# Routing stage rebuilt: a band loaded whole, split logits, ranks by a running sum, a cleared tile between scatters, sends spread over a slot

### What is the reference?

```python
# x (4, 3584, 192): causal convolution, 7 taps per head, softmax over the taps
w = np.exp(weight - weight.max(-1, keepdims=True)); w /= w.sum(-1, keepdims=True) + 1e-09
out = np.einsum('hk,bskhg->bshg', w, x_unf)            # 8 heads of 24 columns
x = out.reshape(14336, 192)
# first mixture: one of 8 experts for each token
logits = x @ w_gate; expert = argmax(logits); gate = softmax(logits)[expert]
x = gate * (relu(x @ w1[expert]) @ w2[expert])          # w1 192x1024, w2 1024x192
# second mixture: the best two of 8, with noise
noisy = x @ w_gate2 + log1p(exp(x @ w_noise)) * noise
out = sum over the best two of softmax weight * (relu(x @ w1b[e]) @ w2b[e])
```

### What was edited?

The band comes from DRAM as a matrix of tap weights; it is shifted, exponentiated (ScalarE), and multiplied with a mask and the inverse of the sum (VectorE), instead of being built in seven rounds. The logits are six products of rounded high and low parts (fp32r) in place of three in fp32, and their 64 lanes hold high and low gates, summed by VectorE. ScalarE takes over part of the convolution's output and the odd lanes. A running sum over a chunk's tiles (`tensor_tensor_scan`) replaces eight of nine rank products by one. All eight folds now stand between chunks. The first slot's rows of each mixture are padded ahead of the scatters, the tables are computed behind the first split of x, and the split of expert 0's weights moves into the chunk loop. GpSimd's `keep_pace` goes; after each scatter it clears a scratch tile of 128x128 and waits for that. In the first mixture its four sends are released one by one during the next slot.

```diff
+        pause = sb("pause", [P, P])
-FOLD_BEFORE_RANKS = {2: 4, 5: 5, 8: 6, 11: 7}
+FOLD_BEFORE_RANKS = {1: 0, 2: 1, 4: 2, 5: 3, 8: 4, 9: 5, 10: 6, 12: 7}
...
 # GpSimd, first stage
-                    keep_pace(c, t)
                     G.indirect_dma_start(rows_dram[0], ..., x_row[:, c % XROW, t, :], None).then_inc(scattered1[c % XROW], 16)
+                    link(G.memset(pause[:], 0.0))
...
 # GpSimd, sends of the first mixture
                     (y2_ready, s + 1),
                     (r_pos_ready, s + 1),
-                    (turns_over, s + 3),
...
+                        if (k, a) == (0, 0):
+                            until((y_ready[0], s + 1))
+                        if (k, a) == (0, 1):
+                            until((hl_ready[0], (s + 1) * PAIRS + 2))
+                        if (k, a) == (1, 0):
+                            until((hl_ready[0], (s + 1) * PAIRS + 4))
+                        if (k, a) == (1, 1):
+                            until((r_pos_ready, s + 2))
                         G.indirect_dma_start(rows_dram[1], ...)
...
 # ScalarE and VectorE, band
+                nc.scalar.activation(band[:, heads], band[:, heads], ACT.Exp).then_inc(band_exped, 1)
+                link(V.tensor_tensor(band_w[:, heads], bc(keep[:].unsqueeze(1), some), bc(tap_div[:, heads].unsqueeze(2), some), ALU.mult))
+                V.tensor_tensor(band[:, heads], band[:, heads], band_w[:, heads], ALU.mult).then_inc(band_ready, 1)
...
 # VectorE, lanes
-                V.tensor_copy(xt_odd[:], bank[5][:, 0:HALF]).then_inc(odd_ready, 1)
+                V.tensor_tensor(xl_even[:], bank[4][:, 0:HALF], xh_even[:], ALU.subtract).then_inc(even_split, 1)
+                V.tensor_tensor(xl_low[:], bank[6][:, 0:HALF], xh_low[:], ALU.subtract).then_inc(low_split, 1)
+                V.tensor_tensor(xl_odd[:], bank[5][:, 0:HALF], xh_odd[:], ALU.subtract).then_inc(odd_split, 1)
...
 # TensorE, logits (and the same for low and odd, then for the low parts xl_)
-                T.matmul(bank[7][:, 0:HALF], g1s[:, 0, :], xt_even[:], start=True, stop=False)
+                T.matmul(logits, g1s[:, 0, :], xh_even[:], start=True, stop=False)
...
 # TensorE, ranks
-                for j in range(CHUNK - 1):
-                    n = CHUNK - 1 - j
-                    T.matmul(bank[2][...], ones_b[0:TILE, 0:TILE], bc(c_mask[:, j:j + 1, :], [TILE, n, E]), start=False, stop=False)
                 T.matmul(ranks.rearrange("p (t e) -> p t e", e=E), ones_b[0:TILE, 0:TILE],
-                         bc(count1[:].unsqueeze(1), [TILE, CHUNK, E]), start=False, stop=True).then_inc(rank_done, 1)
+                         seen[:, :, 0:CHUNK].rearrange("p e t -> p t e"), start=False, stop=True).then_inc(rank_done, 1)
...
 # SyncE, first mixture
-                    sp_.wait_ge(pads_known[m], 1)
-                    pad(0)
                     sp_.wait_ge(due_ready, 1)
                     slot_scattered(0)
-                    sp_.wait_ge(padded[m], 16)
-                    load_rows(0)
+                load_rows(0)
+                sp_.wait_ge(rows_loaded[m], 16)
+                sp_.wait_ge(pads_known[m], 1)
+                pad(0)
```

More of the change, by code:

```diff
@@ L46 @@
 EARLY = E
-EARLY_2 = 2
+EARLY_ROWS = [1, 2]
 NOISE, GATE, TOKEN, INVALID = slice(0, 8), 8, 9, 10
 WEIGHTS = 0
-RANKS = 2 * CHUNK * E
+LANES = 2 * 4 * E
+RANKS = CHUNK * 4 * E
 WORD = 64
@@ L116, in attention_and_two_mixtures @@
         tap_div = sb("tap_div", [P, HEADS])
-        tap_k = sb("tap_k", [P, HEADS - DVE_HEADS, TILE])
-        band = sb("band", [P, HEADS, TILE])
-        g1s = sb("g1s", [P, 3, P])
+        band_w, band = sb("band_w", [P, HEADS, TILE]), sb("band", [P, HEADS, TILE])
+        g1_in = sb("g1_in", [P, 3, LANES])
+        g1s = sb("g1s", [P, 3, LANES], f32r)
         g2 = sb("g2", [P, 3, 2 * GATES])
@@ L127, in attention_and_two_mixtures @@
         x_row = sb("x_row", [TILE, XROW, CHUNK, ROW])
-        xt_even, xt_odd, xt_low = [sb(f"xt_{k}", [P, HALF]) for k in ("even", "odd", "low")]
-        lt = sb("lt", [P, HALF])
+        xh_even, xh_odd, xh_low = [sb(f"xh_{k}", [P, HALF], f32r) for k in ("even", "odd", "low")]
+        xl_even, xl_odd, xl_low = [sb(f"xl_{k}", [P, HALF], f32r) for k in ("even", "odd", "low")]
+        lt = sb("lt", [LANES, HALF])
         x_pair = sb("x_pair", [TILE, CHUNK, DL])
@@ L233, in attention_and_two_mixtures @@
         y2_ready, scattered2 = sem("y2_ready"), [sem(f"scattered2_{k}") for k in ("even", "odd")]
-        row_free, turns_over, landed = sem("row_free"), sem("turns_over"), sem("landed")
-        due_ready, late_ready, first_padded = sem("due_ready"), sem("late_ready"), sem("first_padded")
+        row_free, landed = sem("row_free"), sem("landed")
+        paused = sem("paused")
+        due_ready, late_ready, first_padded = sem("due_ready"), sem("late_ready"), two("first_padded")
         dve_m = two("dve_m")
@@ L302, in _ @@
                               g.rearrange("p (k e) -> p k e", e=E)).then_inc(fold_gates_in, 16)
[L303 to L306, removed]
             for c in range(1, XIN):
                 load_chunk(c)
-            load_turned(FOLD_FIRST)
+            for e in range(2):
+                load_turned(e)
             sp_.wait_ge(setup_pool, 2)
-            for a in range(EARLY_2):
-                sp_.dma_start(rows_dram[1][a * SLOT:(a + 1) * SLOT, :].rearrange("(a p) w -> p a w", p=P),
-                              pad_rows[:]).then_inc(first_padded, 16)
+            for m in range(2):
+                for a in range(EARLY_ROWS[m]):
+                    sp_.dma_start(rows_dram[m][a * SLOT:(a + 1) * SLOT, :].rearrange("(a p) w -> p a w", p=P),
+                                  pad_rows[:]).then_inc(first_padded[m], 16)
             for c in range(XIN, CHUNKS):
                 load_chunk(c)
-                if c in LOADS_AFTER:
-                    load_turned(LOADS_AFTER[c])
+                if c in TURNED_AFTER:
+                    load_turned(TURNED_AFTER[c])
+            sp_.wait_ge(folded, 6)
+            load_w1(0)
+            load_turned(E - 1)
             sp_.wait_ge(folded, E)
-            load_w1(0)
             load_w2(0)
@@ L371, in _ @@
                             else:
-                                with sp_.If(e * WORD + j >= EARLY_2 - 1):
+                                with sp_.If(e * WORD + j >= EARLY_ROWS[1] - 1):
                                     all_sent()
@@ L405, in _ @@
             act.preload_act_table_set("natural_log_exp_and_others")
+            act.dma_start(band[:].rearrange("p h t -> p (h t)"), taps_turned).then_inc(band_loaded, 16)
             act.dma_start(noise_in[:], noise.rearrange("p (t e) -> p t e", e=E)).then_inc(noise_loaded, 16)
@@ L408, in _ @@
             nc.scalar.activation(tap_e[:], tap_s[:], ACT.Exp).then_inc(tap_exped, 1)
+            for half in range(2):
+                heads = slice(HEADS // 2 * half, HEADS // 2 * (half + 1))
+                act.wait_ge(band_shifted, half + 1)
+                nc.scalar.activation(band[:, heads], band[:, heads], ACT.Exp).then_inc(band_exped, 1)
             def split_w1_h(g, p):
@@ L444, in conv_out, with conv_last, gate_to_high @@
                 last.then_inc(conv_out_act, 1)
+            def conv_last(c):
+                act.wait_ge(conv_done[1], c + 1)
+                nc.scalar.activation(
+                    x_row[:, c % XROW, :, META + 6 * GROUP:META + 8 * GROUP].rearrange("p t (h g) -> p h t g", g=GROUP),
+                    bank[1][0:TILE, 0:2 * CHUNK * GROUP].rearrange("p (h t g) -> p h t g", h=2, g=GROUP),
+                    ACT.Copy).then_inc(conv_out_last, 1)
+            def gate_to_high():
+                act.wait_ge(gates_in, 16)
+                nc.scalar.activation(g1s[:], g1_in[:], ACT.Copy).then_inc(gate_high, 1)
             def low_pairs(c):
                 act.wait_ge(conv_out_dve, c + 1)
+                act.wait_ge(conv_out_last, c + 1)
                 act.wait_ge(low_done, c)
@@ L494, in _ @@
                     lanes_out(c + 1)
+                shifted_exp(c)
+                if c + 1 < CHUNKS:
                     other_columns(c + 1)
-                shifted_exp(c)
                 if c + 2 < CHUNKS:
[L498 to L505, removed]
+                    conv_last(c + 2)
+                if W1_HIGH_AT <= c < W1_HIGH_AT + PAIRS:
+                    split_w1_h(0, c - W1_HIGH_AT)
+                if c in FOLD_ACROSS_AT:
+                    fold_across(FOLD_ACROSS_AT[c])
+                if c in FOLD_OUT_AT:
+                    fold_out_of(FOLD_OUT_AT[c])
+                for p in W2_HIGH_AT.get(c, ()):
+                    split_w2_h(0, p)
             for m in range(2):
@@ L584, in _ @@
                 split_x(0)
+                if m == 0:
+                    split_gates_h(slice(0, 1))
+                    for p in range(2, PAIRS):
+                        split_w2_h(0, p)
                 act.wait_ge(tables_ready[m], 1)
@@ L615, in _ @@
```

(185 more changed lines are left out.)

184 lines of the change are left out of this document (90 added, 94 removed).

### What does the profiler show before the change?

The page is one execution under the profiler, slowest core; times in us unless marked ns, Lnnn a source line. Parts: engine busy times, 40 slices in busy tenths (PEclk is TensorE's granted clock), DMA queues, the critical chain, the costliest instruction groups (busy, mean ns, idle before and its releaser), DMA issues.

```text
span 1946.8 us, 50707 instructions
## 1 busy us (share of the span) xinstructions
PE 1886.8 (97%) x14215; PEld 1832.1 (94%) x14216; DVE 1265.6 (65%) x4288; ACT 903.0 (46%) x2391; POOL 909.9 (47%) x1191
## 2 busy tenths in 40 slices
PE   6997999999999999799999999999999999999998
PEld 4776999999999999799999999999999999999998
DVE  5667878777788777755655655655655655656555
ACT  2444545545555554444444544444444444444444
POOL 3777633443343334444444444444444444444544
PEclk8998999999999999899999999999999999999999
DMA  6654433233333332322322322322322322322221
GB/s 225 205 179 147 123 94 120 90 116 102 94 121 100 90 119 87 107 62 63 98 62 62 96 64 63 104 62 64 102 63 63 97 63 67 97 63 84 80 63 48
DMA packets 113592, 185.36 MB, mean 95 GB/s; under 512 B 21548, under 2 KB 89636, under 8 KB 111392
## 3 DMA queue, kind: packets, MB, share of 16 engines
q1 hardware_dynamic: 73120, 104.74, 18.3%
q0 software_dynamic: 40320, 79.90, 12.3%
q10 hardware_dynamic: 128, 0.46, 0.1%
HBM read 111.73 MB, written 77.40 MB: 97 GB/s over the span
## 4 chain that ended last, share of the span: by engine, by line
PE 88%; DVE 6%; issue 3%; DVEq 1%; ACT 1%; DMA 0%; ACTq 0%; POOL 0%; SPq 0%; POOLq 0%
PE bank L1091 27%; PE bank L1092 12%; PE bank L1072 8%; PE bank L1073 8%; PE bank L1075 8%; PE bank L1076 8%; PE bank L1074 8%; PE bank L939 2%; PE bank L1061 2%; DVE h_l L812 1%; PE bank L1062 1%; PE bank L966 1%; DVE band L634 1%; PE bank L970 1%; PE bank L968 1%
## 5 line engine op out<-in xcount | busy, mean ns | idle before, releaser
L1091 PE MATMUL bank<-w2hl,h_h 128*128 128x384 f32 (+1 forms) x2832 | 860.6, 368 | 8.8 <-DVE h_l L812 8.7
L1092 PE MATMUL bank<-w2hl,h_l 128*128 128x192 f32 (+1 forms) x2832 | 719.8, 254 | 0.0
L537 ACT ACTIVATE h_h<-bank 128x512 fp32r<-128x512 f32 x708 | 422.8, 597 | 297.7 <-PE bank L1076 297.6
L812 DVE SCALAR_TENSOR_TENSOR h_l<-bank,h_h 128x512 fp32r<-128x512 f32 x708 | 478.6, 689 | 117.3 <-ACT h_h L537 84.3
L1091 PEld LDWEIGHTS bank<-w2hl,h_h 128*128 128x128 f32 x2832 | 532.0, 188 | 15.2 <-DVE h_l L812 14.5
L1092 PEld LDWEIGHTS bank<-w2hl,h_l 128*128 128x128 f32 x2832 | 541.0, 191 | 0.0
L1072 PE MATMUL bank<-x_h,w1mh 128*128 128x256 f32 x1416 | 403.8, 285 | 9.5 <-DVE x_h L773 9.5
L1220 POOL DMA_INDIRECT rows_of_mixture<-x_in,pos x248 | 242.2, 977 | 356.8 <-ACT x_h L515 285.0
L1075 PE MATMUL bank<-x_h,w1lh 128*128 128x256 f32 x1416 | 400.9, 283 | 0.0
L1073 PE MATMUL bank<-x_l,w1mh 128*128 128x256 f32 x1416 | 400.5, 283 | 0.0
L1076 PE MATMUL bank<-x_h,w1ll 128*128 128x256 f32 x1416 | 400.0, 282 | 0.0
(11 more groups left out here) (185 smaller groups left out, 1863.8 us busy)
## 6 DMA issues: line engine op xcount, KB each, us to landing
rows<-rows_of_mixture SPq DMA_DIRECT2D x179, 208.0 KB, 2.7
raw<-in_w_of_both SPq DMA_DIRECT2D x17, 1024.0 KB, 6.6
raw<-in_w_of_both SPq DMA_DIRECT2D x17, 768.0 KB
x_in<-in_x SPq DMA_DIRECT2D x16, 768.0 KB, 4.8
out<-zeros SPq DMA_DIRECT2D x61, 192.0 KB
rows_of_mixture<-pad_rows SPq DMA_DIRECT2D x20, 208.0 KB, 10.1
rows_of_mixture<-x_in,pos POOLq DMA_INDIRECT x248
so_far<-out,at_n POOLq DMA_INDIRECT x232, 2.8
```

The lines of the kernel that those rows point to most:

```text
L537: nc.scalar.activation(h_h[:, 2 * p:2 * p + 2, :].rearrange("p c t -> p (c t)"), bank[1 + p][:], ACT.Relu).then_inc(hh_ready[m], 1)
L812: V.scalar_tensor_tensor(h_l[:, 2 * p:2 * p + 2, :].rearrange("p c t -> p (c t)"), bank[1 + p][:], 0.0, h_h[:, 2 * p:2 * p + 2, :].rearran ...
L1091: T.matmul(dst, h_h[:, c, tok], both, start=(c == 0), stop=False)
L1092: last = T.matmul(bank[5 + a][:, 0:width], h_l[:, c, tok], w2hl[:, c, 0:width], start=False, stop=(c == F // P - 1))
```

### How fast was the old version?

| | before |
|---|---|
| measured time, median of 3 | 1947.51 us |
| profiled execution, time / span | 1948.5 us / 1946.8 us |
| PE, DVE, ACT, POOL busy | 97%, 65%, 46%, 47% |
| PE busy in 50 to 100 us | 50.00 of 50.00 us |
| PE busy in 151 to 166 us | 4.81 of 15.00 us, granted clock 0.89 to 0.50 |
| logits of one chunk on PE (L966, L968, L970) | 0.83 + 0.75 + 0.75 us |
| first / last scatter of the first stage starts (POOL L1201) | 42.0 / 204.6 us |
| a scatter and its repeat, 69.45 to 70.70 us | 0.94 us in 1.25 us |
| a scatter's median time to landing | 2.5 us |
| copy of 448 columns from PSUM on DVE (L673) | 0.62 us |
| PE busy in 600 to 700 us (first mixture) | 98.67 of 100.00 us |

### What happened to the run time?

Change in run time: +1.1%.

The changed kernel takes 1968.25 us (median of 6 runs, 1965.87 to 1970.56), the kernel before 1947.79 us beside it. The ratio is 1.0106, with a 95% interval of 1.0093 to 1.0119: slower by about 20 us.

The account below looks back on a forecast made before the run. It took TensorE to limit routing, with VectorE becoming the other limit, and the landing of all scatters to gate expert 1's first load. Sum: 1947.5 - 5 (load) + 2 (clock) - 2.5 (sends, tables) = 1942 us, range 1925 to 1954.

Parts of the forecast that it names:

- The term of the sum that failed: Load for expert 1's first slot, issued at 217.72 us before: predicted 5 us sooner, entered as -5 in the sum.
- The faster first stage: Routing of 16 chunks, limited by TensorE: shorter path predicted to start the first slot at 145 us, 22 us sooner.
- Most of this cannot reach the end: Expert 1's first load needs every scatter landed, so of 22 us at the first slot only 5 us reach that load.
- The length of the chain of scatters: GpSimd's 128 scatters: 1.40 us each in place of 1.25, 181 us with marks, from near 29 us, landed near 212.
- Which load waits for the last chunk: Row loads after routing: the load for expert 1's first slot, after expert 0's six slots, needs every scatter landed.
- The clock: TensorE's wait of about 14 us at expert 1's first load may cost 2 us of clock.
- The sends and the tables: In the slots: spread sends and shorter tables may give 2 to 3 us back, entered as -2.5 in the sum.
- the slower side: If clearing and waiting make a scatter 1.55 us, 128 end near 230 us, kernel about 1962 us; chance of slower 0.22.

### Why was the prediction wrong?

The forecast was 1942 us, from 1925 to 1954; the time is 1968.25 us against 1947.79 before.

**Main cause.** GpSimd clears a 128x128 scratch tile after each of the 128 scatters and waits for it. With that alone taken out of the changed kernel the time falls from 1968.25 to 1933.05 us, and with that alone added to the old kernel it rises from 1948.06 to 1980.58 us. The scatters are one chain on GpSimd, and expert 0's row loads wait until chunks have landed: the last was marked as landed at 229.6 us in place of 207.1, TensorE waited 26.4 us for rows behind its first slot, where the old kernel waited for none, and all behind it moved.

**The term of the sum that failed.** The forecast had the load of expert 1's first rows go out 5 us sooner than at 217.72 us, and took that for the gain. It went out at 237.19 us, 19.5 us later, and the kernel took 20.5 us longer. That is 24.5 us of the 26 us by which the forecast was off. About 17.5 of them are the last landing (229.6 us against a forecast of 212), and about 7 are the time from the last landing to that load, which the forecast put at almost nothing.

**The faster first stage: right in its direction, too large.** The forecast had the first slot at 145 us, 22 us sooner than 167.43. It started at 155.54 us, and at 153.50 us with the clear taken out. The first band product did start 11 us sooner (11.87 against 23.25 us). But the chunks gave almost nothing: from the second chunk's logits to the last chunk's it took 107.2 us (32.35 to 139.54), and 108.2 us before (41.77 to 149.92). A chunk without a fold fell from 7.0 to about 5.8 us, but four more folds of 2.7 us took back 10.8 us, and TensorE waited 3.8 us for VectorE and ScalarE in the last of these chunks. The gap between the last rank products and the first slot did not go away either; it fell from 12.3 to 9.3 us. In it TensorE stood 6.7 us before its first slot. VectorE was computing the slots' tables until 153.2 us, now behind the first split of x; that this is what TensorE waited for fits the code, but the trace does not name it. The whole of the change but the clear was worth 15 us.

**"Most of this cannot reach the end": right for the changed kernel, for the reason given.** The step of the argument that named the landing of all scatters as the gate held. Over six kernels, with and without the clear, the time less the moment at which expert 1's first rows are loaded is 1729.0 to 1732.0 us. But it is the clear that makes the landing the limit. With the clear taken out TensorE waited for rows only 0.3 us behind its first slot, the first slot started 13.9 us sooner than in the old kernel, and the time fell by 15.0 us: the whole gain reached the end.

**The length of the chain of scatters: mis-sized, and this turned the result.** The forecast took 1.40 us a scatter and 181 us for 128, from 29 to 210 us. They began 3 us later than forecast, and from the first start to the last it was 194.8 us, 32.2 to 227.0. Two terms were short:

- The step was 1.44 us: 0.95 for the scatter, 0.22 for the clear, 0.28 of idle time, where the forecast had 0.94, 0.20 and 0.23, rounded up to 1.40. Over the 112 steps within chunks that is 5 us.
- At each chunk's border the idle time before the next scatter rose from about 0.22 to 0.77 us, and with the clear and the mark the step there was 2.08 us. The forecast had 1.40 us and the mark of 0.09 there; over 15 borders that is 9 us, the larger part. The idle time stayed at 0.77 us when the clear was shortened to one element.

Against the changed kernel without the clear, a chunk of eight scatters took 12.19 us in place of 9.96, 2.23 us more; over 16 chunks that is 35.7 us, and the last scatter moved by 34.7 us, from 192.3 to 227.0.

**Which load waits for the last chunk: one slot too late.** The forecast held that only expert 1's first load needs all chunks. Expert 0's sixth slot needs them too: in the kernel before that load went out at 207.94 us, 0.9 us behind the mark that records the last landing, and after the change at 230.47 us, again 0.9 us behind it. Expert 1's load follows one slot later, at 237.19 us, 7.6 us behind the mark. The forecast let it go out as soon as all had landed. The two loads before the sixth slot's also waited, for the 12th and the 14th chunk, at 191.47 and 215.88 us.

**The clock.** The forecast allowed one wait of 14 us and 2 us of clock. There were three waits behind the first slot, of 11.5, 12.3 and 2.5 us, and the granted clock was 0.50 in 210 to 220 us, with TensorE busy for 1.12 of 10 us; that is the lower of its two levels, 1.2 GHz. The Trainium skill ("TensorE: Matmul & The Clock Gate", Part 1) says that the throttled state is the default and that activity releases it; the trace agrees, since the clock was 1.00 throughout 180 to 200 us in the kernel without the clear, where TensorE was busy for all 20 us. But the slow stretches of the changed kernel lie ahead of its last wait, which ended at 233.21 us; behind it the clock was 1.00 up to 260 us, and what was lost ahead of it was lost in a time that the scatters set. So no clock cost of 2 us shows in the result.

**The sends and the tables: 2 to 3 us were expected, and neither shown nor excluded.** With the four waits that spread the sends taken out, the changed kernel took 1968.59 us, against 1968.25, but its four runs lie from 1965.34 to 1974.31 us. The shorter tables were not run alone.

The forecast named the slower side with the right mechanism, a scatter of 1.55 us and 1962 us in all. Averaged over a chunk, a scatter took 12.19 / 8 = 1.52 us. That case had the last landing near 230 us, and it came at 229.6; the time is 6 us above its 1962, which fits the slot between that landing and expert 1's load. The forecast held it for the less likely case because it costed the clear by its own 0.20 us and not by the idle time that came with it at each chunk's border.

### What carries over to other kernels?

A queue of GpSimd scatters is a serial chain: multiply every instruction put between two of them by their number, and then ask which load waits for the last one to land. Before counting a gain on TensorE, look at how soon the load that waits for this chain leaves behind the last landing; where it leaves at once, as here (207.94 against 207.1 us), the chain has to become shorter or start sooner by as much as TensorE gains. Then look at how long TensorE still has work in hand: here, with a one-element clear, a last landing 5.6 us later than in the old kernel moved the next expert's load by only 2.8 us. And cost a waited instruction by the step it leaves, not by its own length: here a one-element clear of 0.09 us with its wait took half as much from the kernel as the full one (1949.71 and 1968.25 us, against 1933.05 without).

### What did the runs show of the hardware?

- In these kernels an indirect transfer (one tile of 112 rows) occupied GpSimd for 0.94 us and repeated every 1.25 us. Without the clear, the 0.09 us landing mark between two of them cost nothing: the step across it was still 1.24 us (101.57 to 102.81). With a clear that is waited for the idle time before a chunk's first scatter was 0.77 us, whether the tile had 128x128 elements or one, and 0.21 to 0.23 us without. That instructions behind the scatter are readied while it runs, and that the wait stops this, fits these numbers but was not shown; no run had the clear without its wait.
- Clearing 128x128 elements took 0.22 us and one element 0.09 us, so 16,383 more elements added 0.13 us.
- The recorded end of a scatter is not its landing: landing came 2.5 us after issue (median in the kernel before), while the record is 0.94 us long. The Trainium skill ("Perfetto Trace Analysis", DMA Instruction — SWDGE (GPSIMD)) says that the profile's end is the end of writing descriptors, not of moving the data; the trace agrees that the data land later, as the last mark came 1.6 us after the last scatter's recorded end (205.5 to 207.1 us in the kernel before); that the record ends with the descriptors no run here shows.
